# One list's pad ahead of the first tile's load, seven behind it on GpSimd; rows for the sum by their own load

## The chip, the cores and the metric

One core of one Trainium2 chip runs the whole program in one launch. The metric is the device time of the program in microseconds (us). The core's engines run their own instruction queues: TensorE (PE, with its weight loads as PEld), VectorE (DVE), ScalarE (ACT), GpSimd (POOL) and SyncE (SP, which here only issues transfers). They wait for one another by semaphores. A transfer (DMA) is issued by SP, ACT or POOL and carried out by 16 DMA engines that all queues share.

## The reference, cut to what matters

Attention over pooled keys and values feeds a dense layer (4608 tokens, 512 wide, 2048 inside), whose result feeds a mixture of eight experts. The change touches the expert part alone:

```python
skip_score = x @ w_skip
do_compute = skip_score > 0
out = x.copy()
xc = x[do_compute]
logits = xc @ w_gate
e_idx = np.argmax(logits, axis=1)
probs = softmax(logits)                      # sum + 1e-9 in the denominator
gate_w = probs[np.arange(len(xc)), e_idx]
for e in range(8):
    mask = e_idx == e
    h = np.maximum(xc[mask] @ w1[e], 0.0)    # 512 -> 1024
    y[mask] = gate_w[mask, None] * (h @ w2[e])
out[do_compute] = xc + y
```

How many tokens an expert gets is only known while the program runs.

## The kernel before

**First block.** Attention and the dense layer run in blocks of 384 tokens. As each block of the dense layer's second half is done, DVE scores its rows and finds for each row a place in `lists`, a DRAM array of eight regions, one per expert, with rows of 528 numbers: the 512 of x, the 8 logits less the largest, the token's number, and filler. POOL scatters the rows there, 128 at a time, by three indirect DMAs per block (`scatter`, L1569; the semaphore `scattered`). An expert's list ends at any row, and a tile takes 128 rows, so 128 pad rows whose token number is out of range are written behind the end of each list: `pad(eng, e)` loads the list's end into a register (L359) and issues one DMA of 264 KB (L360) from `pad_row`. `ends_ready` says that DVE has the ends. In this kernel SP issues the pads of lists 0 to 2 and ACT those of lists 3 to 7. SP then waits for pad 0, for the last store of y and for all scatters (L571), and loads the first tile's rows, `lists[0:P]`, into `e_rows` (L572).

**The barrier.** The first block ends with a barrier of all five engines (L296): each drains its own queue, then waits for POOL, which releases all. "The passage" is the time from the last dense matmul to the first expert matmul.

**Weights.** Each expert has eight pieces of 512 KB in fp32: four of w1 (`W1_PIECES`, 0 to 3) and four of w2 (`W2_PIECES`, 4 to 7). SP loads a piece into `e_raw[i]` (L285, L287), ACT copies it to its high part (`take_high`, L291), and DVE subtracts to get the low part (`take_low`, L294), so that three passes of matmuls give fp32 accuracy. There is one `e_raw` per piece, and the load of the next expert's piece waits for DVE's low part (`lo_done`). Two sets of split weights alternate between experts. Ahead of the barrier ACT splits expert 1's pieces 0 to 3, and DVE takes the low parts of 0 and 1.

**Second block.** Every engine runs a loop over the tiles of expert e (`tiles`, bounds in registers), then its share of the splits for later experts: ACT and DVE the W2 pieces of e+1 and the W1 pieces of e+2, eight in all. For a tile i, PE multiplies by w1 in two halves (`pe_h`, L1721), transposes the halves (`pe_hT`, L1713), transposes the next tile's rows (`pe_xT`, L1702), and multiplies by w2 (`pe_y`, L1732). ACT does the ReLU (`h_act`, L1759), the high parts (L1747, L1765), the exponentials of the logits (`e8`, L1768), and then a copy of the *next* tile's rows from `e_rows` to one of two slots of `e_kept` (L1752; `kept`, L1775 for the first tile), which holds them for the final sum. SP loads `e_rows` for tile i+2 (L1675) once that copy and PE's transposes are done. DVE copies the token numbers to `token_i` (L1803), adds gate * y to the kept rows of the tile before (`take_result`, L1805), takes the low parts (L1813, L1798), and works out the gate in three small steps: sum, add, reciprocal (L1820, L1822, L1824). POOL stores a tile's result by an indirect DMA (L1849), waits until it has landed, and gives DVE leave for the next one.

The code sets the order on each engine by hand.

Of the kernel before, what the change touches and what calls it, by code (L numbers as in the profile page):

```python
# [8 lines left out]
ALU = mybir.AluOpType  # L9
ACT = mybir.ActivationFunctionType  # L10
AX = mybir.AxisListType
# [149 lines left out]
def network(nc, q, k, v, w_in, w_out, w_skip, w_gate, w1, w2, out):  # L161
# [98 lines left out]
    e8 = exp_mem.put("e8", [P, NE])  # L260
    gate = exp_mem.put("gate", [P, 1])
# [12 lines left out]
    with ExitStack() as ctx:  # L274
# [18 lines left out]
        def take_low(e, i):  # L293
            return nc.vector.tensor_tensor(ew[e % 2][1][i][:], e_raw[i][:], ew[e % 2][0][i][:].bitcast(F32), ALU.subtract)  # L294

        with ExitStack() as banks:  # L296
# [34 lines left out]
            ends_ready, pad_turn, act_pad_turn, padded, bounds_chain = sem("ends_ready"), sem("pad_turn"), sem("act_pad_turn"), sem("padded"), sem("bounds_chain")  # L331
# [24 lines left out]

            def pad(eng, e):

                end = eng.value_load(ends[0:1, e:e + 1], min_val=e * REGION, max_val=e * REGION + TOKENS)  # L359
                return eng.dma_start(lists[bass.ds(end, P), :], pad_row[:])  # L360
# [4 lines left out]
            def _(sp):  # L365
# [201 lines left out]
                for e in range(1, 3):  # L567
                    pad(sp, e).then_inc(padded, 16)
# [347 lines left out]
            def _(act):  # L916
# [711 lines left out]
        with ExitStack() as banks:  # L1628
# [8 lines left out]
            xT_ready, kept = Count(sem("xT_ready"), 1), Count(sem("kept"), 1)  # L1637
# [4 lines left out]
            y_ready, e_done, result_ready = Count(sem("ey_ready"), 1), Count(sem("e_done")), Count(sem("result_ready"))  # L1642
            stored, sent = sem("e_stored"), Count(sem("e_sent"), 2)
            g_chain, store_turns, loads_over, cleared = sem("g_chain"), sem("store_turns"), sem("loads_over"), sem("cleared")
# [19 lines left out]
            def _(sp):  # L1664
# [4 lines left out]

                def load_tile(i):  # L1670
                    row = sp.value_load(list_rows[0:1, i:i + 1] if isinstance(i, int) else list_rows[0:1, bass.ds(i, 1)],
                                        min_val=0, max_val=(NE - 1) * REGION + TOKENS)
                    kept.wait(sp, i)
                    xT_ready.wait(sp, i)
                    sp.dma_start(e_rows[:], lists[bass.ds(row, P), :]).then_inc(e_rows_in, 16)  # L1675

# [202 lines left out]
```

## Time and profile before

| | |
|---|---|
| median of 3 runs | 1373.27 us (1369.97, 1373.27, 1373.37) |
| the profiled execution's own time | 1369.74 us |
| its span, first to last instruction | 1368.0 us |
| PE busy | 1310.6 us, 96% of the span |
| DVE, ACT, POOL busy | 52%, 37%, 17% |
| mean DMA rate over the span | 119 GB/s |

The span is what the trace covers; 1.7 us of the run's time lie around it. PE is busy in nearly every stretch, so time can only be won where PE stands still or where it is made to do less. In the rows, times are in us unless they say ns. A row of the timeline gives start, duration, engine, line, operation, output<-inputs, and in brackets how long the engine had been idle and who ended that. "SPq" and "POOLq" are an engine's sequencer, which issues DMAs and handles registers and semaphores.

### The profile page before, as it was taken

To read this page: it belongs to the slowest core of one execution; us is meant where nothing else is said; L and a number is where in the kernel's file an instruction comes from. 1 tells how busy PE (TensorE), PEld (TensorE's weight loads), DVE (VectorE), ACT (ScalarE), POOL (GpSimd) and SP (SyncE) were. 2 spreads that over 40 slices of the span, in tenths; PEclk is the share of its full clock that TensorE was granted. 3 is DMA by queue.
4 is the path that set the end of the run, shared out by engine and by line. 5 is a ranking of instruction groups with operands and counts; after the bars stand their busy time and mean duration, and the time that the engine had idled before them with its cause. 6 is when DMAs were issued, how large, how long until landed. Compare 5 with 4: busy or idle time off the path is not lost. (4 is left out here: it accounts for less than half of the span.)

```text
span 1368.0 us, 20173 instructions
## 1 busy us (share of the span) xinstructions
PE 1310.6 (96%) x6984; PEld 1129.9 (83%) x6984; DVE 717.3 (52%) x1748; ACT 499.6 (37%) x952; POOL 234.6 (17%) x214
## 2 busy tenths in 40 slices
PE   5899999999999999999999999999689999999997
PEld 4678888888888999999999999999567888888776
DVE  6845555455331227655577655676866222222833
ACT  4646545445353422222222222223355232223733
POOL 4934343141210200000000000000200000000000
PEclk9999999999999999999999999999889999999999
DMA  8754564544322660322102332021677111111821
GB/s 226 203 160 125 165 166 129 149 126 131 90 82 70 217 253 32 109 104 93 69 35 94 116 117 93 20 90 71 228 245 275 39 43 43 47 39 40 300 70 41
DMA packets 136033, 162.22 MB, mean 119 GB/s; under 512 B 45042, under 2 KB 90098, under 8 KB 135952
## 3 DMA queue, kind: packets, MB, share of 16 engines
q1 hardware_dynamic: 130112, 147.63, 34.2%
q0 software_dynamic: 5120, 12.19, 2.3%
q10 hardware_dynamic: 720, 1.35, 0.3%
q8 instruction: 47, 0.77, 0.2%
q14 instruction: 34, 0.28, 0.1%
HBM read 109.05 MB, written 56.98 MB: 121 GB/s over the span
## 5 line engine op out<-in xcount | busy, mean ns | idle before, releaser
L1229 DVE TENSOR_TENSOR g_lo<-g_full,g_hi 128x384 fp32r<-128x384 f32 x192 | 119.3, 621 | 279.3 <-ACT g_hi L1064 279.3
L767 PE MATMUL p_h<-x_hi,win_hi 128*128 128x384 f32 x768 | 264.3, 344 | 0.5 <-DVE x_lo L1224 0.5
L767 PE MATMUL p_h<-x_hi,win_lo 128*128 128x384 f32 x768 | 258.9, 337 | 0.0
L767 PE MATMUL p_h<-x_lo,win_hi 128*128 128x384 f32 x768 | 257.7, 336 | 0.0
L1062 ACT ACTIVATE g_full<-p_h 128x384 f32<-128x384 f32 x192 | 94.0, 490 | 415.7 <-PE p_h L767 415.5
L797 PE MATMUL p_y<-wout_hi,g_hi 128*128 128x512 f32 x576 | 230.9, 401 | 0.0
L797 PE MATMUL p_y<-wout_hi,g_lo 128*128 128x512 f32 x576 | 227.3, 395 | 0.0
L797 PE MATMUL p_y<-wout_lo,g_hi 128*128 128x512 f32 x576 | 226.7, 394 | 0.0
L1329 DVE CUSTOM_DVE_ANT_0 product<-rows,w_score 128x512 f32<-128x512 f32 x297 | 186.7, 688 | 0.0
L1732 PE MATMUL pe_y<-e,hT 128*128 128x512 f32 x672 | 170.1, 402 | 4.7 <-DVE hT L1813 4.7
L1721 PE MATMUL pe_h<-e,exT 128*128 128x512 f32 x672 | 169.1, 401 | 1.5 <-DVE exT L1798 1.5
L767 PEld LDWEIGHTS p_h<-x_hi,win_hi 128*128 128x128 f32 x768 | 144.4, 188 | 9.4 <-issue 1.9
L1721 PEld LDWEIGHTS pe_h<-e,exT 128*128 128x128 f32 x672 | 125.5, 190 | 29.3 <-issue 1.9
L767 PEld LDWEIGHTS p_h<-x_lo,win_hi 128*128 128x128 f32 x768 | 144.3, 188 | 5.8
L1732 PEld LDWEIGHTS pe_y<-e,hT 128*128 128x128 f32 x672 | 122.4, 189 | 30.5 <-DVE result L1805 5.9
L767 PEld LDWEIGHTS p_h<-x_hi,win_lo 128*128 128x128 f32 x768 | 144.0, 188 | 0.0
L797 PEld LDWEIGHTS p_y<-wout_hi,g_lo 128*128 128x128 f32 x576 | 108.0, 188 | 23.7
L797 PEld LDWEIGHTS p_y<-wout_hi,g_hi 128*128 128x128 f32 x576 | 108.3, 188 | 21.3 <-issue 4.2
L797 PEld LDWEIGHTS p_y<-wout_lo,g_hi 128*128 128x128 f32 x576 | 108.2, 188 | 17.5
L1569 POOL DMA_INDIRECT lists<-rows,place_i x36 | 36.3, 1009 | 481.1 <-DVE place_i L1374 434.7
L1813 DVE TENSOR_TENSOR hT<-pe_hT,hT 128x512 fp32r<-128x512 f32 x56 | 38.7, 691 | 114.7 <-ACT hT L1765 114.7
L1064 ACT ACTIVATE g_hi<-p_h 128x384 fp32r<-128x384 f32 x192 | 93.8, 489 | 0.0
(170 smaller groups left out, 1378.1 us busy)
## 6 DMA issues: line engine op xcount, KB each, us to landing
e_raw<-in_moe_w SPq DMA_DIRECT2D x64, 512.0 KB, 5.1
xT_hi<-x_hi SPq DMA_DIRECT2D x24, 384.0 KB, 3.4
xT_lo<-x_lo SPq DMA_DIRECT2D x24, 384.0 KB, 4.0
y_half<-y_sb SPq DMA_DIRECT2D x12, 768.0 KB, 4.1
x_hi<-xT_hi SPq DMA_DIRECT2D x12, 768.0 KB, 6.0
x_lo<-xT_lo SPq DMA_DIRECT2D x12, 768.0 KB, 7.6
rows<-y_half SPq DMA_DIRECT2D x12, 768.0 KB, 4.6
out<-rows SPq DMA_DIRECT2D x12, 768.0 KB, 3.6
```

Source lines behind the costliest of these rows:

```text
L767: last = nc.tensor.matmul(p_h[s % 2][:, 0:BT], win[pw][:, slot, ch * P:(ch + 1) * P], x[px][:, ch, cols], start=ch == 0 and i == 0, stop=c ...
L797: last = nc.tensor.matmul(p_y[:, j, :], g[s % G_RING][pg][:, j * P:(j + 1) * P], wout[pw][:, slot_of(f), :], start=f == first_f and i == 0 ...
L1062: nc.scalar.activation(g_full[s % 2][:], p_h[s % 2][:, 0:BT], ACT.Silu)
L1064: nc.scalar.activation(g[s % G_RING][0][:], p_h[s % 2][:, 0:BT], ACT.Silu).then_inc(g_hi_done, 1)
L1229: nc.vector.tensor_tensor(g[s % G_RING][1][:], g_full[s % 2][:], g[s % G_RING][0][:].bitcast(F32), ALU.subtract).then_inc(g_lo_done, 1)
L1329: nc.vector.tensor_tensor_reduce(out=product[:, i % 2, :], in0=rows[b % 2][:, j, 0:DM], in1=w_score[:, n, :], scale=1.0, scalar=0.0, op0=A ...
L1569: nc.gpsimd.indirect_dma_start(out=lists[:, :], out_offset=bass.IndirectOffsetOnAxis(place_i[:, j:j + 1], 0), in_=rows[b % 2][:, j, :], in ...
L1721: last = nc.tensor.matmul(p_h[:, half, :], exT[px][:, ch, :], w1_p(e, pw, ch, half), start=n == 0, stop=n == 3 * DC - 1)
L1732: last = nc.tensor.matmul(p_y[:], hT[ph][:, f, :], w2_p(e, pw, f), start=half == 0 and n == 0, stop=half == 1 and n == 11)
L1813: nc.vector.tensor_tensor(hT[1][:, half * 4:half * 4 + 4, :], p_hT[:, half], hT[0][:, half * 4:half * 4 + 4, :].bitcast(F32), ALU.subtract ...
```

## The change

1. **Pads.** SP issues the pad of list 0 alone in the first block. ACT issues none. POOL issues the pads of lists 1 to 7, behind the barrier and behind the landing of the first tile's rows, each with a semaphore of its own (`padded[e]`). SP waits for `padded[1]` before the load of tile 1 and for `padded[e + 2]` before the tile loop of expert e.
2. **Splits.** ACT splits expert 1's pieces 4 to 6 as well ahead of the barrier. DVE leaves piece 1's low part to the second block, where it stands between its two memsets and the first tile's `exT`, and takes the low part of piece 4 behind those of 2 and 3. After expert 0's tile this leaves five pieces to ACT and seven to DVE, where there were eight each.
3. **Rows for the sum.** ACT's copies of the rows (L1752, L1775) go. SP loads a tile's rows a second time, straight into `e_kept` (`load_kept`), behind the load of the tile after it.
4. **Gate and token.** ACT's exponential gives the sum by `accum_out`, and DVE's sum goes. POOL instead of DVE copies the token numbers.

```diff
@@ first block, SP, ACT, DVE @@
                 pad(sp, 0).then_inc(first_padded, 16)
-                for e in range(1, 3):
-                    pad(sp, e).then_inc(padded, 16)
                 sp.wait_ge(first_padded, 16)
...
                 for i in W1_PIECES:
                     take_high(act, 1, i)
-                act.wait_ge(ends_ready, 1)
-                act.sem_inc(act_pad_turn, 1)
-                for e in range(3, NE):
-                    pad(act, e).then_inc(padded, 16)
+                act.wait_ge(g_used, LAST + 1)
+                for i in W2_PIECES[:3]:
+                    take_high(act, 1, i)
...
                 first_low(FIRST_ORDER[7])
-                for i in range(2):
-                    dve.wait_ge(hi_done, i + 1)
-                    take_low(1, i).then_inc(lo_done, 1)
+                dve.wait_ge(hi_done, 1)
+                take_low(1, 0).then_inc(lo_done, 1)
@@ second block, SP @@
                 def load_tile(i):
...
-                    kept.wait(sp, i)
                     xT_ready.wait(sp, i)
                     sp.dma_start(e_rows[:], lists[bass.ds(row, P), :]).then_inc(e_rows_in, 16)
 
+                def load_kept(i):
+
+                    row = row_of(i)
+                    token_ready.wait(sp, i)
+                    e_done.wait(sp, i)
+                    result_ready.wait(sp, i)
+                    sp.sem_inc(kept_turns, 1)
+                    sp.dma_start(e_kept[:, bass.ds(i % 2, 1), :].rearrange("p a n -> p (a n)"), lists[bass.ds(row, P), :]
+                                 ).then_inc(kept_in, 16)
+
+                sp.dma_start(e_kept[:, 0, :], lists[0:P, :]).then_inc(kept_in, 16)
                 sp.wait_ge(lo_done, NR)
                 load_piece(sp, 1, FIRST_ORDER[NR - 1])
-                sp.wait_ge(padded, 16 * (NE - 1))
+                sp.wait_ge(padded[1], 16)
                 load_tile(1)
+
+                def load_next(i):
+                    load_tile(i + 2)
+                    load_kept(i + 1)
+
                 load_weights(2, W1_PIECES)
                 for e in range(NE):
-                    tiles(sp, e, lambda i: load_tile(i + 2))
+                    if e + 2 < NE:
+                        sp.wait_ge(padded[e + 2], 16)
+                    tiles(sp, e, load_next)
@@ second block, ACT @@
-                    result_ready.wait(act, i + 1)
+                    act.wait_ge(kept_in, 16 * i + 16)
+                    gate_taken.wait(act, i)
                     nc.scalar.activation(e8[:], e_kept[:, bass.ds(i % 2, 1), C_LOGIT:C_LOGIT + NE].rearrange("p a n -> p (a n)"),
-                                         ACT.Exp).then_inc(e_done.sem, 1)
-                    take_rows(i + 1)
+                                         ACT.Exp, accum_out=e_sum[:]).then_inc(e_done.sem, 1)
...
-                        for i in W2_PIECES:
+                        for i in W2_PIECES[3:] if e == 0 else W2_PIECES:
                             take_high(act, e + 1, i)
@@ second block, DVE @@
-                    nc.vector.tensor_copy(token_i[:], e_kept[:, bass.ds((i + 2) % 2, 1), C_TOKEN:C_TOKEN + 1].rearrange("p a n -> p (a n)"))
...
-                    nc.vector.reduce_sum(gate[:], e8[:], AX.X).then_inc(g_chain, 1)
...
-                    nc.vector.tensor_scalar(gate[:], gate[:], 1e-9, None, ALU.add).then_inc(g_chain, 1)
...
+                    nc.vector.tensor_scalar(gate[:], e_sum[:], 1e-9, None, ALU.add).then_inc(gate_taken.sem, 1)
...
+                take_lows(1, (1,))
                 low_xT(0)
                 dve.wait_ge(cleared, 3)
-                take_lows(1, W1_PIECES[2:])
+                take_lows(1, (2, 3, 4))
                 for e in range(NE):
                     tiles(dve, e, tile)
                     if e + 1 < NE:
-                        take_lows(e + 1, W2_PIECES)
+                        take_lows(e + 1, W2_PIECES[1:] if e == 0 else W2_PIECES)
@@ second block, POOL @@
-                nc.gpsimd.memset(e_kept[:], 0.0).then_inc(cleared, 1)
+                nc.gpsimd.memset(e_kept[:, 1, :], 0.0).then_inc(cleared, 1)
...
+                pool.wait_ge(e_rows_in, 16)
+                pool.sem_inc(others_turn, 1)
+                for e in range(1, NE):
+                    pad(pool, e).then_inc(padded[e], 16)
...
                 def tile(i):
+                    pool.wait_ge(kept_in, 16 * i + 16)
+                    nc.gpsimd.tensor_copy(token_i[:], e_kept[:, bass.ds(i % 2, 1), C_TOKEN:C_TOKEN + 1].rearrange("p a n -> p (a n)")
+                                          ).then_inc(token_ready.sem, 1)
+                    token_ready.wait(pool, i + 1)
                     result_ready.wait(pool, i + 2)
```

Where instructions stand in a row now. First ACT at the end of a tile of expert 0 and behind it; the numbers 04 to 07 are expert 1's high pieces 4 to 7, 00 those of expert 2. Before:

```order
L1765 ACTIVATE hT_179<-pe_hT 128x512
L1768 ISA
L1768 ACTIVATE e_173<-e_kept 128x8
L1750 ISA
L1752 ISA
L1752 ACTIVATE e_kept<-e_rows 128x528
L1658 REGISTER_ALU
L1658 COMPARE_AND_BRANCH
L291 ACTIVATE e_04_159<-e_raw_118 128x1024
```

And in the changed kernel:

```order
L1781 ACTIVATE hT_180<-pe_hT 128x512 [waits ey_ready,hT_ready]
L1783 ISA
L1785 ISA [waits gate_taken,kept_in]
L1785 ACTIVATE e_173,e_sum<-e_kept 128x8
L1657 REGISTER_ALU
L1657 COMPARE_AND_BRANCH
L292 ACTIVATE e_07_162<-e_raw_121 128x1024 [waits e_in7]
```

The copy of the rows between the exponential and the first split is gone, and the first split is piece 7 instead of piece 4.

Then SP in a tile's loop body of expert 0 and behind it. Before:

```order
L1671 TENSOR_LOAD list_rows
L1671 ISA x2
L72 REGISTER_ALU
L1675 ISA [waits xT_ready,kept]
L1675 DMA e_rows<-lists 128x528
L1658 REGISTER_ALU
L1658 COMPARE_AND_BRANCH
L287 DMA e_raw_118<-in_moe_w 128x2x512 [waits lo_done]
```

And in the changed kernel:

```order
L1676 ISA [waits xT_ready]
L1676 DMA e_rows<-lists 128x528
L1670 ISA
L1670 TENSOR_LOAD list_rows
L1670 ISA x2
L1685 ISA [waits result_ready,token_ready,e_done]
L1685 DMA e_kept<-lists 128x528
L1657 REGISTER_ALU
L1657 COMPARE_AND_BRANCH
L288 DMA e_raw_118<-in_moe_w 128x2x512 [waits lo_done]
```

A second load, with three waits of its own, now stands between the tile's load and the loads of the later experts' weights.

Last, POOL at the end of its seven pads and in a tile of expert 0, in the changed kernel; before, its tile held the store `out<-result,token_i` alone:

```order
L300 DMA lists<-pad_row 128x528
L1652 TENSOR_LOAD bounds
L1652 ISA x2
L1652 TENSOR_LOAD bounds
L1652 ISA x2
L1657 UNCONDITIONAL_BRANCH
L1657 ISA
L1865 ISA
L1865 COPY token_i<-e_kept 128x1
L72 REGISTER_ALU x2
L1870 DMA out<-result,token_i 4608x512
```

The token copy, for which SP's second load waits, stands behind all pads, and later behind the landing of the store before it.

## Rows read from the trace of the kernel before

**Rows 1.** Windows: length; busy by engine (instructions); granted PE clock, DMA share, GB/s.

```profile
985.00:990.00 5.00, 0.00 (x0) 0.00 (x0) 4.72 (x10) 0.54 (x1) 1.95 (x2) 0.50 0.97 365
...
1018.40:1032.90 14.50, 12.95 (x61) 10.17 (x60) 12.27 (x17) 10.98 (x15) 0.97 (x1) 1.00 0.86 305
1061.10:1073.60 12.50, 12.50 (x61) 10.21 (x60) 3.38 (x9) 3.51 (x7) 0.97 (x1) 1.00 0.14 43
```

**Rows 2.** Waits of TensorE in the second block: total us, times, longest.

```profile
PE pe_y L1732 <- DVE hT L1813: 4.7, 6, 0.8
```

**Rows 3.** The barrier, line L296: durations in ns (min/median/max), start times in us.

```profile
L296 DVEq DRAIN  x1: 3532/3532/3532, 988.5 to 988.5; - x1
...
L296 POOLq DRAIN  x1: 3013/3013/3013, 991.3 to 991.3; - x1
...
L296 SPq EVENT_SEMAPHORE  x1: 17/17/17, 994.5 to 994.5; - x1
```

**Rows 4.** Timeline of the passage.

```profile
984.69 3.29 SPq L360 DMA_DIRECT2D lists<-pad_row  x3
...
985.48 6.64 ACTq L360 DMA_DIRECT2D lists<-pad_row  x5
...
986.30 0.97 POOL L1569 DMA_INDIRECT lists<-rows,place_i  x1 [0.30 <-issue]
...
988.44 3.50 DVE L294 TENSOR_TENSOR e<-e_raw,e 128x1024 fp32r<-128x1024 f32 x3
991.20 0.34 SPq L572 DMA_DIRECT2D e_rows<-lists  x1
...
995.06 1.09 PE L1702 MATMUL pe_xT<-ident,e_rows 128*128 128x128 f32 x4 [13.43 <-PEq L296]
...
996.81 0.69 DVE L1798 TENSOR_TENSOR exT<-pe_xT,exT 128x512 fp32r<-128x512 f32 x1 [1.32 <-ACT exT L1747]
...
997.47 0.35 SPq L1675 DMA_DIRECT2D e_rows<-lists  x1
```

**Rows 5.** Scatters, line L1569, issue to landing: the last three, then the first 30.

```profile
DMA to landing us min/median/max: 2.8/3.8/4.8
...
DMA to landing us min/median/max: 2.1/2.7/4.8
```

**Rows 6.** Timeline of a one-tile expert, 1018.4 to 1034.5.

```profile
1020.03 1.18 PE L1732 MATMUL pe_y<-e,hT 128*128 128x512 f32 x4 [0.78 <-DVE hT L1813]
...
1022.17 0.20 ACT L1768 ACTIVATE e<-e_kept 128x8 f32 x1
1022.27 0.64 ACT L1752 ACTIVATE e_kept<-e_rows 128x528 f32 x1
...
1022.80 7.69 ACT L291 ACTIVATE e<-e_raw 128x1024 fp32r<-128x1024 f32 x8
...
1023.89 9.18 DVE L294 TENSOR_TENSOR e<-e_raw,e 128x1024 fp32r<-128x1024 f32 x8 [0.43 <-ACT e L291]
1025.14 3.77 SPq L287 DMA_DIRECT2D e_raw<-in_moe_w  x4
...
1032.97 0.15 DVE L1803 CAST token_i<-e_kept 128x1 uint32 x1
1033.04 0.75 DVE L1805 SCALAR_TENSOR_TENSOR result<-pe_y,gate,e_kept 128x512 f32<-128x512 f32 x1
```

**Rows 7.** Timeline behind expert 0's tile.

```profile
1009.39 9.18 DVE L294 TENSOR_TENSOR e<-e_raw,e 128x1024 fp32r<-128x1024 f32 x8 [0.43 <-ACT e L291]
...
1010.64 3.77 SPq L287 DMA_DIRECT2D e_raw<-in_moe_w  x4
```

**Rows 8.** POOL's first store, line L1849, issued at 1020.1: from issue to landing.

```profile
DMA to landing us min/median/max: 4.9/4.9/4.9
```

**Rows 9.** Four weight loads, line L285, 1029.7 to 1033.1: from issue to landing.

```profile
DMA to landing us min/median/max: 4.9/5.5/5.7
```

**Rows 10.** Timeline of POOL: a scatter beside DVE's low parts.

```profile
967.17 1.77 POOL L1569 DMA_INDIRECT lists<-rows,place_i  x1 [38.68 <-DVE place_i L1374]
```

More of the change, by code:

```diff
@@ L294, in take_low, with pad @@
             return nc.vector.tensor_tensor(ew[e % 2][1][i][:], e_raw[i][:], ew[e % 2][0][i][:].bitcast(F32), ALU.subtract)
+        def pad(eng, e):
+            end = eng.value_load(ends[0:1, e:e + 1], min_val=e * REGION, max_val=e * REGION + TOKENS)
+            return eng.dma_start(lists[bass.ds(end, P), :], pad_row[:])
         with ExitStack() as banks:
@@ L1635, in network @@
             p_y = ps("pe_y", [P, DM])
-            xT_ready, kept = Count(sem("xT_ready"), 1), Count(sem("kept"), 1)
+            xT_ready, kept_in, token_ready = Count(sem("xT_ready"), 1), sem("kept_in"), Count(sem("token_ready"), 1)
             xT_hi_done, xT_lo_done = Count(sem("xT_hi_done")), Count(sem("xT_lo_done"))
@@ L1640, in network @@
             hT_ready, hT_hi_done, hT_lo_done = Count(sem("hT_ready"), 2), Count(sem("hT_hi_done")), Count(sem("hT_lo_done"), 2)
-            y_ready, e_done, result_ready = Count(sem("ey_ready"), 1), Count(sem("e_done")), Count(sem("result_ready"))
+            y_ready, e_done, result_ready = Count(sem("ey_ready"), 1), Count(sem("e_done"), 1), Count(sem("result_ready"), 1)
+            padded, others_turn = [sem(f"padded{e}") for e in range(NE)], sem("others_turn")
             stored, sent = sem("e_stored"), Count(sem("e_sent"), 2)
-            g_chain, store_turns, loads_over, cleared = sem("g_chain"), sem("store_turns"), sem("loads_over"), sem("cleared")
+            gate_taken, g_chain, kept_turns, store_turns, loads_over, cleared = Count(sem("gate_taken"), 1), sem("g_chain"), sem("kept_turns"), sem("store_turns"), sem("loads_over"), sem("cleared")
             def w1_p(e, part, ch, half):
@@ L1689, in _ @@
                 sp.wait_ge(e_rows_in, 16 * last + 32)
+                sp.sem_inc(loads_over, 1)
+                sp.wait_ge(kept_in, 16 * last + 16)
                 sp.sem_inc(loads_over, 1)
@@ L1743, in _ @@
                 h_done.grant(act)
+                e_done.grant(act)
                 def high_xT(i):
@@ L1747, in high_xT @@
                     nc.scalar.activation(exT[0][:], p_xT[:], ACT.Copy).then_inc(xT_hi_done.sem, 1)
-                def take_rows(i):
-                    act.wait_ge(e_rows_in, 16 * i + 16)
-                    result_ready.wait(act, i)
-                    nc.scalar.activation(e_kept[:, bass.ds(i % 2, 1), :].rearrange("p a n -> p (a n)"), e_rows[:], ACT.Copy
-                                         ).then_inc(kept.sem, 1)
                 def tile(i):
@@ L1787, in _ @@
             def _(dve):
-                for s in (kept, hT_lo_done):
-                    s.grant(dve)
+                hT_lo_done.grant(dve)
+                gate_taken.grant(dve)
+                result_ready.grant(dve)
                 def take_lows(e, pieces):
```

21 lines of the change are left out of this document (9 added, 12 removed).

## The prediction

> **What bounds the kernel now.** I read first how each engine is busy in windows over the span, then what TensorE waits for in the second block, then the barrier and the timeline around it, last a cycle of a one-tile expert. PE is the bound nearly everywhere: a tile that stands alone takes 12.50 us, all of it PE busy [rows 1]. It stands still in two kinds of place.
>
> The first is the passage. PE's longest wait is 13.4 us, ended by the barrier [rows 4]. At the barrier DVE's drain ends at 992.0 (988.5 + 3.5), ACT has issued its last pad at 992.1, and POOL's drain is last, at 994.3: it begins at 991.3 and takes 3.0 us. Release is at 994.5 [rows 3, 4], PE's first transpose at 995.06 [rows 4]. What starts POOL's drain is the landing of its last scatter, issued at 986.30 and landed 4.8 us later, at 991.1; SP's load of the first tile's rows, issued at 991.20, waited for the same landing, and not for the pads as such [rows 4, 5]. So ACT's five pads are not last at the barrier in their issue. They matter as traffic: from 985 to 990 the DMA engines are 0.97 busy at 365 GB/s [rows 1]. The last three scatters took up to 4.8 us, the thirty before them 2.7 in the median [rows 5].
>
> The second is the six tiles that follow a group of eight splits. Such a cycle takes 14.50 us instead of 12.50 [rows 1], and PE shows six waits for DVE [rows 2]. One cycle, read round: PE starts `pe_y` at 1020.03; ACT comes to the exponential at 1022.17, to the copy of rows at 1022.27 and to its first split at 1022.80; DVE, idle for 0.43 us until that split is done, takes eight low parts in 9.18 us from 1023.89, then the token copy at 1032.97 and the result at 1033.04, and its next low part lets `pe_y` start 14.5 us after the last one [rows 6]. DVE's eight low parts, at 1.15 us each, are the body of the cycle. ACT's copy and DVE's small steps are its joints.
>
> **The pads.** Seven pads leave the stretch before the barrier. Behind them what is left of 984 to 990 is three scatters and one pad. I take the last scatter's landing at 2.7 us from issue, the median of the thirty, and keep 2.1 and 4.8 as ends [rows 5]. It then lands at 989.0, 2.1 us earlier. POOL's drain, kept at 3.0 us, ends at 992.2. What is late next: DVE, with one low part less (1.15 us), is drained at 990.9; ACT's three more splits, 1.05 us each behind the four it had, end near 988.5 in the room where it issued pads until 992.1 [rows 4]; SP's load of the first rows had 3.3 us to the release (991.2 to 994.5) and has 3.3 again (989.1 to 992.4). So POOL is still last. **Worth 2.1 us**, from 0 (landing unchanged) to 2.7.
>
> Behind the barrier the pads cost POOL time. No row shows a plain DMA issued by POOL. A pad was issued every 1.5 us by SP and every 1.6 by ACT [rows 4], an indirect one takes POOL 0.97 us plus 0.30 [rows 4], against 0.34 for SP's issue [rows 4]. A pad with its register load then takes between 1.3 and 2.6 us of POOL; I take 2.1, SP's 1.5 plus the 0.6 by which POOL's issue is longer. Counted in the clock of before, pad 1 goes out at 996 and lands by 999; SP's load of tile 1, before at 997.5 [rows 4], moves to 999.5 and lands by 1002.5, with some 2 us to spare: `pe_y`, before which PE turns tile 1's rows, starts 14.5 us ahead of 1020.03. Seven pads end near 1011, POOL's first token copy stands behind them, SP's second load behind that, and the weight loads of expert 2 behind that load: the first goes out at 1012 instead of 1010.6 [rows 7]. Those pieces are split from 1021 on, and a load takes 5.5 us at the worst median [rows 9]. I count nothing for this. The cover is gone when the last pad starts after about 1014; then each us more costs one us.
>
> The new low part of piece 1 takes 1.15 us on DVE ahead of `exT`, where it was idle for 1.3 us [rows 4]; nothing, or 0.2 us at most.
>
> **The splits.** Behind expert 0's tile DVE took eight low parts from 1009.39 [rows 7]. Now it takes seven: 1.15 us less. The first three have their high parts already, so DVE needn't wait for ACT: 0.35 us of the 0.43 are won, the rest goes to the end of its gate steps. ACT has five splits instead of eight and is free earlier too, but it runs beside the longer chain, and nothing is added for it. With 0.07 us for the token copy the next `pe_y` starts at 1018.45 instead of 1020.03. **Worth 1.6 us**, from 1.1 to the 2.0 at which PE itself is the bound (14.50 - 12.50).
>
> **Rows for the sum, gate and token.** In each of the other five cycles ACT's first split is 0.63 us behind the exponential's start and could be 0.1 behind it [rows 6]. But the exponential now also gives a sum. The trace has no such operation on ACT; I bound it by nothing and by 0.4 us (twice the exponential's own 0.20), and take 0.2, one more operation like it. On DVE the gate has two steps instead of three, about 0.2 us less, and can then take the first low part no more than some 0.35 us earlier. Token copy gone from DVE: 0.07. Sum per cycle 0.4, from 0.1 to 0.6. **Worth 2.0 us** for five, from 0.5 to 3.0. Plain tiles are PE-bound and don't change.
>
> What this adds: 264 KB per tile, and two hand-overs. POOL's store, issued at 1020.1, landed after 4.9 us [rows 8]; only then comes the token copy, only then SP's second load, about 7 us behind `pe_y` instead of the present 5.1 for the first weight load [rows 6]. SP's weight loads are paced by DVE, 1.13 us apart, but take only 0.4 us to issue, so they catch up by the fourth. The last of eight lands some 21.5 us behind `pe_y` and is split 23 us behind it. Traffic: eight pieces of 524 KB, two loads of rows and a store make 5.0 MB in 14.1 us, 355 GB/s, where before 4.7 MB took 14.5 at a share of 0.86 and a rate (305 in the window) that leaves some of it in the next one; the engines have shown 365 at 0.97 [rows 1]. That is close to full. I count nothing, and it is a rival below.
>
> One rule speaks against moving small work to POOL. At 967.17 a scatter took 1.77 us [rows 10] where the last one took 0.97 [rows 4]; DVE was then in a low part, with both inputs in SBUF. The Trainium skill says why, on the page SBUF — State Buffer, section Who interferes with whom: a DVE instruction with two SBUF inputs and a GpSimd instruction that reads SBUF exclude each other, and the later one waits for the whole of the other. This trace agrees for the scatter.
>
> **The sum.** 2.1 + 1.6 + 2.0 = 5.7 us. The profiled execution took 1369.74 us, so it would take 1364.0; it lies 3.5 us below the median of the three, 1373.27. I forecast against the median: 1367.6 us.
>
> **Rivals.** *POOL and DVE hold each other up.* The token copy of each tile falls into DVE's low parts, 6 to 7 us behind `pe_y`. If it holds DVE for its own length, 0.2 us by the token copy's 0.15 on DVE [rows 6], and DVE's chain is the cycle, half of what the five cycles gain is lost: 1.0 us of 2.0, and 1368.6. Against it: a copy that is the later one waits itself and hurts nobody. Chance 0.15.
>
> *The scatter's landing doesn't shorten.* Of the thirty earlier ones one also took 4.8 us with no pad near [rows 5]. Then the barrier is released as late as before, and 3.6 us remain: 1369.7. Against it: the DMA engines are full in just that stretch [rows 1]. Chance 0.12.
>
> *The transfers become the bound of the one-tile cycles.* If 5.0 MB don't fit into 14.1 us the five cycles stay at 14.5: 3.7 us remain, 1369.6. Chance 0.10.
>
> *Slower: the pads hold up SP on POOL.* Mechanism: POOL's seven pads, its first token copy, SP's second load, the weight loads of experts 2 and 3, and ACT's and DVE's splits behind them. It decides from 2.6 us a pad (the last then starts after 1014). At 4.5 us a pad the chain is late by 7 x 4.5 - 18 = 13.5 us, and the kernel takes 1367.6 + 13.5 = 1381. For it: `ends` took ACT long to read while transfers were heavy, since its pads came 1.6 us apart although the issue itself takes 0.4 [rows 4]. Against it: even with POOL's slower issue that makes 2.1. Chance 0.08.
>
> **How the numbers follow.** The forecast has 0.55, with gains of 4.2 to 7.7 us. A measurement of this kernel can tell about 0.3%, 4.1 us. Faster by more: the forecast and the first rival, less a tenth of it for their lower ends, 0.68. Within: the second and third rival and that part, 0.24. Slower by more: 0.08. The range runs from the largest gain against the lowest run of before, 1369.97 - 7.7 = 1362.3, to the smallest gain of the middle rivals, 2.3 us against the median, 1371.0. It leaves out the slower rival and a tenth for both ends.
>
> **What would show it.** In the changed kernel: POOL's last scatter landing at 989.0 and the release of the barrier near 992.4; between that and the second tile no wait of PE for rows; the second `pe_y` 23.9 us behind the release, instead of 25.5; the five later cycles at 14.1 us; the pads on POOL 2.1 us apart; the first weight load of expert 2 at 19 to 20 us behind the release. The prediction is wrong if POOL's drain grows, if the cycles stay at 14.5 or the pads take more than 2.6 us each.

## The result, and the profile after

The changed kernel takes 1367.19 us, median of 11 runs (1365.1 to 1369.83), the kernel before 1373.27, also of 11: ratio 0.9962, 95% interval 0.9953 to 0.9971, so 4.0 to 6.5 us less. The profiled execution took 1367.11 us, with a span of 1365.5; it is only 2.6 us shorter than the profiled execution of before (1369.74). Both are single executions, and the last scatter of the first block was issued at 986.30 us before and at 988.43 now: the changed kernel comes to the passage 2.1 us late. The change does nothing there: the same matmuls run 0.6 us earlier than before at 35 us of the span and 2.1 us later at 67 us, and they stay 2.12 us later up to the passage. So distances from that scatter on are what compares.

Timeline of the passage in the kernel after, answering to [rows 4]:

```profile
986.83 0.38 SPq L300 DMA_DIRECT2D lists<-pad_row  x1
...
988.43 0.98 POOL L1567 DMA_INDIRECT lists<-rows,place_i  x1 [0.30 <-issue]
...
991.23 0.35 SPq L572 DMA_DIRECT2D e_rows<-lists  x1
...
995.24 1.09 PE L1723 MATMUL pe_xT<-ident,e_rows 128*128 128x128 f32 x4 [11.48 <-PEq L303]
...
996.38 0.60 POOL L300 DMA_DIRECT2D lists<-pad_row  x1 [1.24 <-issue]
...
1001.25 0.35 SPq L1676 DMA_DIRECT2D e_rows<-lists  x1
...
1005.10 0.54 POOL L300 DMA_DIRECT2D lists<-pad_row  x1 [1.50 <-issue]
...
1006.39 1.17 PE L1753 MATMUL pe_y<-e,hT 128*128 128x512 f32 x4
```

Landings of the last three scatters in the kernel after, against 2.8/3.8/4.8 in [rows 5]:

```profile
DMA to landing us min/median/max: 2.7/2.8/3.0
```

POOL's drain at the barrier, L303, and at the program's end, L1626, in the kernel after (ns, min/median/max, and start):

```profile
L303 POOLq DRAIN  x1: 3016/3016/3016, 991.3 to 991.3; - x1
...
L1626 POOLq DRAIN  x1: 2927/2927/2927, 1362.3 to 1362.3; - x1
```

and the one at the end in the kernel before:

```profile
L1628 POOLq DRAIN  x1: 2351/2351/2351, 1365.4 to 1365.4; - x1
```

The passage did what was forecast: from the last scatter's issue to PE's first transpose 6.81 us instead of 8.76. The seven pads start 1.45 us apart. But the first tile's `pe_y` comes 11.15 us behind that transpose, where it was 10.47 before. And the drain at the very end is 0.58 us longer.

Timeline of a one-tile cycle in the kernel after, answering to [rows 6]:

```profile
1019.28 1.17 PE L1753 MATMUL pe_y<-e,hT 128*128 128x512 f32 x4 [0.19 <-DVE hT L1826]
...
1021.42 0.20 ACT L1785 ACTIVATE e<-e_kept 128x8 f32 x1
1021.52 0.19 ACT L1785 ACTIVATION_READ_ACCUMULATOR e<-e_kept 128x1 f32 x1
...
1021.61 7.68 ACT L292 ACTIVATE e<-e_raw 128x1024 fp32r<-128x1024 f32 x8
...
1022.71 9.17 DVE L295 TENSOR_TENSOR e<-e_raw,e 128x1024 fp32r<-128x1024 f32 x8 [0.20 <-ACT e L292]
...
1027.02 0.37 POOL L1865 CAST token_i<-e_kept 128x1 uint32 x1 [6.57 <-issue]
1027.73 0.36 SPq L1685 DMA_DIRECT2D e_kept<-lists  x1
1028.31 1.93 SPq L288 DMA_DIRECT2D e_raw<-in_moe_w  x4
...
1033.29 0.47 PE L1753 MATMUL pe_y<-e,hT 128*128 128x512 f32 x1 [0.73 <-DVE hT L1826]
```

The cycle is 14.01 us instead of 14.50. ACT's first split starts 0.19 us behind the exponential's start, it was 0.63; DVE's first low part follows it. SP, whose second load waits for the token copy, issues that load 8.45 us behind `pe_y` and then all weight loads back to back. They pile up. Landings of four of them in the cycle shown (line L286, against 4.9/5.5/5.7 in [rows 9]):

```profile
DMA to landing us min/median/max: 8.8/9.3/10.0
```

ACT's last split in the next cycle, from the timeline:

```profile
1042.62 1.06 ACT L292 ACTIVATE e<-e_raw 128x1024 fp32r<-128x1024 f32 x1 [0.24 <-DMA e_raw<-in_moe_w]
```

The last weight load lands 23.3 us behind `pe_y` (1042.59), and ACT waited 0.24 us for it. That is the edge.

**The sum in the two traces.** Passage -1.95, first tile +0.67, group behind it -1.61 (12.89 instead of 14.50), five cycles of 14.00 to 14.02 us -2.45, end +0.58: -4.76 us. With the 2.13 us by which the first block was late that leaves 2.63, and the two executions differ by 2.63 (their spans by 2.5).

### The profile page after: what moved, and what is told of

Its sections match the earlier page's. It is cut to its first block and busy times, and to the rows that moved or that the text cites. A ratio compares the mean times of both kernels' runs of the same rounds, so it can differ in the third digit from the quotient of the medians.

```text
span 1365.5 us, 20344 instructions
## 1 busy us (share of the span) xinstructions
PE 1311.6 (96%) x6984; PEld 1131.1 (83%) x6984; DVE 710.8 (52%) x1691; ACT 487.0 (36%) x951; POOL 244.8 (18%) x249
```

## The experiments

Times "against before" are ratios to runs of the kernel before on the same chip, with 95% intervals. Every trace was also read at the same marks; the table shows them in us. "Cycles" are the five one-tile cycles behind the group of the first tile. The last column is the time from PE's start behind the barrier to the place where its granted clock was back at 1.00.

| kernel | scatter to PE's start | PE's start to first pe_y | to second pe_y | cycles | last drain | PE's start to full clock |
|---|---|---|---|---|---|---|
| before | 8.76 | 10.47 | 14.50 | 14.50 | 2.35 | 5.7 |
| changed | 6.81 | 11.15 | 12.89 | 14.00 | 2.93 | 7.2 |
| pads_only | 6.65 | 10.50 | 14.49 | 14.50 | 2.92 | 5.8 |
| rows_only | 9.01 | 10.45 | 14.04 | 14.01 | 2.35 | 5.7 |
| pads_and_splits | 6.66 | 11.48 | 13.16 | 14.49 | 2.92 | 7.9 |
| pads_and_rows | 7.04 | 11.42 | 14.04 | 14.01 | 2.93 | 7.8 |
| busy_passage | 11.80 | 10.38 | 12.90 | 14.01 | 2.93 | fell anew, back at 5.8 |
| pads_by_sync | 6.64 | 10.48 | 12.89 | 14.01, one 16.32 | 2.35 | 5.7 |
| early_token | 6.65 | 11.04 | 12.90 | 14.01 | 2.92 | 6.9 |
| gpsimd_low | 6.66 | 11.04 | 16.93 | 19.2 to 21.7 | 2.92 | 6.9 |
| sync_and_token | 6.80 | 11.33 | 12.90 | 14.01 | 2.35 | 7.6 |
| gpsimd_low_ahead | 6.65 | 10.94 | 12.48 | 15.1 to 15.9 | 2.35 | 6.7 |
| busy_tensor | 8.27 | 9.63 | 12.89 | 14.01 | 2.35 | back ahead of it |
| busy_shorter | 6.67 | 8.80 | 13.79 | 14.01 | 2.35 | never fell |

**pads_only**: the kernel before, with item 1 of the change.

```diff
-                for e in range(1, 3):
-                    pad(sp, e).then_inc(padded, 16)
...
-                for e in range(3, NE):
-                    pad(act, e).then_inc(padded, 16)
...
+                pool.wait_ge(e_rows_in, 16)
+                for e in range(1, NE):
+                    pad(pool, e).then_inc(padded[e], 16)
```

> The kernel before with the pads alone moved: one ahead of the first tile's load, seven by GpSimd behind the barrier; splits and rows as before. Theory (the pads' descriptors held the last scatter): last scatter lands 2.7 us after its issue instead of 4.8, from its issue to TensorE's first instruction behind the barrier 6.8 us instead of 8.8, cycles stay 14.50 us. The time falls by 2.0 us if the 0.7 us that the first tile lost in the trace of the changed kernel (its pe_y 11.15 us behind TensorE's start instead of 10.47) was chance, by 1.3 us if the pads' transfers beside that tile cause it. Rival (the short landing was chance, and it was the emptier passage that helped in no way): landing 4 to 5 us, 8.8 us, time within 0.5 us of before.

1371.28 us; 0.9995 against before (0.9986 to 1.0004). The last three scatters landed in 2.7/2.8/3.0 us and PE started 2.1 us sooner behind the last of them. In rows_only, where the pads stand as before, the landings are 2.8/4.4/4.9. Over all traces the last scatter landed in 2.7 to 3.1 us in the twelve with moved pads, and in 4.8 and 4.9 us in the two without. So the pads' traffic did hold the last scatter. The drain at the end takes 0.57 of the 2.1 us back, and here the first tile took nothing. The 1.5 us that this leaves lie inside the interval, as does nothing at all.

**rows_only**: the kernel before, with items 3 and 4.

```diff
-                    take_rows(i + 1)
...
+                    load_kept(i + 1)
```

> The kernel before with the rows for the sum loaded by their own DMA, the exp that sums, and the token's copy by GpSimd; pads and splits as before. Theory (ScalarE's first split starts 0.43 us earlier behind the exp, and DVE's token copy of 0.06 us is gone): one-tile cycles 14.01 us instead of 14.50, five of them 2.4 us less; passage as before (scatter 4.8 us, 8.8 us to TensorE's start), eight splits ahead of the second pe_y, 14.5 us from the first tile's. Rival (weight transfers bound the cycles, since the load for the sum holds SP until GpSimd has copied the token): the weight loads come back to back, and the second and third cycle stay above 14.2 us; time 0.5 to 1.5 us less than before.

1370.3 us; 0.9987 (0.9978 to 0.9997). All cycles are 14.0 us, the one behind expert 0 too, though the loads came back to back. The rival's mechanism was there, but its price wasn't: the cycles had just enough room.

**pads_and_splits** and **pads_and_rows**: the changed kernel without items 3 and 4, and the changed kernel without item 2. Of the second, against the changed kernel:

```diff
-                for i in W2_PIECES[:3]:
-                    take_high(act, 1, i)
```

> The changed kernel with the rows for the sum copied by ScalarE as before. Theory (terms add up): 2.0 us of the passage and 1.6 us of the eighth split: 3.6 us less than before, or 2.9 if the first tile loses 0.7; second pe_y 12.9 us behind the first tile's instead of 14.5; the other cycles 14.50. Rival (the splits in the passage hold the barrier: ScalarE or DVE drain last): the gain of the eighth split comes back at the barrier, release 0.5 to 1.6 us later than with the pads alone, 2 us less than before in all.

> The changed kernel without the additional splits in the passage. Theory: 2.0 us of the passage and 5 x 0.49 us of the cycles, 4.4 us less than before (3.8 if the first tile loses 0.7); six cycles instead of five at most gain, as the second pe_y comes 14.0 us behind the first tile's: then 0.5 more, 4.9. The first tile's loss tells whether it is ScalarE and DVE idling in the passage (no split there: loss larger) or the pads' transfers (same loss). Rival: the splits are worth nothing, and the time equals the changed kernel's, 6.1 us less than before.

1369.92 us, 0.9982 (0.9973 to 0.9991), and 1367.44 us, 0.9970 (0.9958 to 0.9982). The splits don't hold the barrier (6.66 us). They are worth 1.15 us beside the new rows (14.04 to 12.89), one low part, and 1.33 beside the old ones, where 1.6 was expected. The first tile lost 1.0 us in both, so neither ACT's idling nor the splits cause it.

What does is seen when rows_only and pads_and_rows are laid side by side. Windows of PE (length, busy, granted clock, DMA share, GB/s) in rows_only, then in pads_and_rows:

```profile
981.00:1001.00 20.00, 4.82 (x15) 0.50 0.84 294
1001.50:1006.00 4.50, 4.50 (x25) 1.00 0.91 362
```

```profile
981.00:1001.00 20.00, 6.79 (x20) 0.50 0.66 227
1001.50:1006.00 4.50, 4.50 (x26) 1.00 0.98 354
```

PE's first transpose in the timeline of rows_only, then of pads_and_rows:

```profile
995.65 1.09 PE L1724 MATMUL pe_xT<-ident,e_rows 128*128 128x128 f32 x4 [13.68 <-DMA e_rows<-lists]
```

```profile
993.49 1.09 PE L1721 MATMUL pe_xT<-ident,e_rows 128*128 128x128 f32 x4 [11.71 <-PEq L303]
```

PE stood idle in the passage, and the clock was at its lower level (1.2 GHz) from 981 in both. PE began again 2.16 us sooner in the second, and the clock still came back at the same place, between 1001.0 and 1001.5. What was won in front of the first tile was in part spent at half clock: its `pe_y` is 1.18 us sooner (1004.91 against 1006.09), not 2.16.

All eleven traces with an idle TensorE in the passage bear this out, by the table. Where the clock was back 5.7 to 5.8 us behind PE's start, the first `pe_y` came 10.45 to 10.50 us behind that start; at 6.7 to 7.2 us it came after 10.94 to 11.15, at 7.6 to 7.9 us after 11.33 to 11.48. That is about 0.45 us for each us more at the lower level, whatever else a kernel changed.

**busy_passage**: the changed kernel; TensorE multiplies in the passage.

```diff
+                def keep_busy(n):
+                    for _ in range(n):
+                        nc.tensor.matmul(p_h[1][:, 0:P], ident[:], ident[:], start=True, stop=True)
...
+                keep_busy(12)
                 rank(NB - 1)
+                keep_busy(70)
```

> The changed kernel with TensorE given work in the passage: 12 multiplications of ident by itself (128x128, into a bank that nobody reads) ahead of the last ranking product and 70 behind it. Theory (the granted clock of 0.50 that met the first tile for 5.7 to 7.9 us in all traces so far belongs to the idle passage, and it is what gives back a part of an earlier release): the clock stays 1.00 through the passage, pe_xT's four go 0.11 us apart instead of 0.22, the first pe_y comes 10.5 - 2.9 = some 7.6 to 8 us behind TensorE's start instead of 10.5 to 11.5, and the time falls by 3 us against the changed kernel, if DVE's and ScalarE's steps of that tile allow it (1.5 if they take over). Rival (the clock at 0.50 has another cause than TensorE's idleness): the clock falls at the same place and the time stays; if the added work lasts beyond the barrier, the start comes later by the same amount, up to 5 us slower.

1371.83 us; 0.9992 (0.9983 to 1.0001). 70 were too many: PE's start went 5.0 us back, to 11.80 us behind the scatter. That hides what the clock is worth. And the clock was 1.00 through the passage, but fell right behind the 2.3 us in which PE has little to do, since it waits for `exT`, so that it still met the first tile. Windows of busy_passage:

```profile
986.00:1000.00 14.00, 14.00 (x126) 1.00 0.30 109
1000.80:1003.10 2.30, 0.63 (x4) 1.00 0.77 207
1003.30:1006.50 3.20, 3.20 (x8) 0.50 0.83 328
```

**pads_by_sync**: the changed kernel, pads by SP behind the barrier.

```diff
-                for e in range(1, NE):
-                    pad(pool, e).then_inc(padded[e], 16)
...
+                sp.wait_ge(e_rows_in, 16)
+                for e in range(1, 5):
+                    pad(sp, e).then_inc(padded[e], 16)
                 sp.wait_ge(padded[1], 16)
                 load_tile(1)
+                for e in range(5, NE):
+                    pad(sp, e).then_inc(padded[e], 16)
```

> The changed kernel with the seven pads issued by SyncE behind the barrier (four ahead of the second tile's load, three behind it) instead of GpSimd. Theory (the 0.58 us by which GpSimd's drain at the program's end grew, 2.93 instead of 2.35 us in all four traces with its pads, comes from its having issued plain transfers): the last drain is back at 2.35 us, the rest as in the changed kernel: 0.6 us less than that. The pads on SP cost 0.9 us each, the second tile's load moves by under 1 us, nobody waits. Rival (the drain has to do with the token's copy or the longer program): drain stays 2.9, time stays.

1368.25 us; 0.9970 (0.9959 to 0.9981). The drain is back at 2.355 us. But the third cycle took 16.32 us. The chain that ended last there, start, us and what:

```profile
1031.59 0.77 SPq L286
1032.36 0.04 issue
1032.40 10.41 DMA e_raw<-in_moe_w
1042.82 0.02 issue
1042.84 0.28 ACT e L292
```

The last weight load landed 24.3 us behind `pe_y` (1042.82 against 1018.48), 1.0 us beyond the 23.3 of the changed kernel, and the cycle lost 2.3 us. The lateness alone makes 1.0 of it. PE waited 2.08 us for ACT, which had been held by that load, and then the granted clock fell, as it had not behind the 1.06 us that PE waits there in the changed kernel. Timeline of pads_by_sync, then a window of its PE:

```profile
1044.78 0.74 PE L1740 MATMUL pe_hT<-ident,h_act 128*128 128x128 f32 x4 [2.08 <-ACT h_act L1781]
1045.19 3.32 PE L1748 MATMUL pe_h<-e,exT 128*128 128x512 f32 x7
```

```profile
1045.20:1048.60 3.40, 3.40 (x12) 0.50 0.93 308
```

The seven `pe_h` took 3.32 us, where they take 1.9 at full clock: that is the rest. So a weight transfer can bound a cycle, as the third rival of the prediction had it, and the changed kernel is one microsecond away from it. Whether the volume is the cause, as that rival had it too, the next run tells.

**early_token**: the changed kernel; the next tile's token is copied to a tile of its own right behind a store's issue.

```diff
+                    nc.gpsimd.tensor_copy(token_i[:], token_next[:]).then_inc(token_moved, 1)
...
                         in_offset=None, bounds_check=past, oob_is_err=False).then_inc(stored, 16)
+                    take_token(i + 1)
                     pool.wait_ge(stored, 16 * i + 16)
```

> The changed kernel with the token of the next tile copied by GpSimd into a second small tile right behind a store's issue, not behind its landing, so that SP's load for the sum need not wait for that landing. Theory (SP's load for the sum, 8.5 and 9.6 us behind pe_y in the second and third cycle, holds the eight weight loads, which then come back to back and land last 0.24 us too late): the load goes 2.3 to 2.6 us behind pe_y, right behind the exp; the weight loads follow DVE's pace, 1.13 us apart; landings 5 to 6 us instead of up to 11.4; the chain that ended last shows no weight transfer. Time 0 to 0.3 us less, since the cycles were hardly bound by it. Rival (the transfers' volume is the cause): landings stay above 8 us and the chain keeps its transfer.

1367.16 us; 0.9960 (0.9946 to 0.9973). SP's queue in that cycle, from the timeline:

```profile
1022.52 0.36 SPq L1687 DMA_DIRECT2D e_kept<-lists  x1
1024.45 3.78 SPq L289 DMA_DIRECT2D e_raw<-in_moe_w  x4
1028.99 3.74 SPq L287 DMA_DIRECT2D e_raw<-in_moe_w  x4
```

and the landings of the loads on L287:

```profile
DMA to landing us min/median/max: 5.2/5.5/5.8
```

The same bytes, paced by DVE again, land in 5.5 us instead of 9.3. The queueing was the hand-over's doing, not the volume's. The last one lands 18.4 us behind `pe_y` (1038.18 against 1019.77). The time can't be told from the changed kernel's, as the theory had it.

**gpsimd_low**: early_token; GpSimd takes the low part of piece 5 behind each expert's tiles.

```diff
                     tiles(pool, e, tile)
+                    if e + 1 < NE:
+                        pool.wait_ge(hi_done, NR * e + BY_POOL + 1)
+                        nc.gpsimd.tensor_tensor(...)
```

> The kernel early_token with one of the eight low parts of each expert from the second on (piece 5) made by GpSimd: 128x1024, at the 1.38 to 1.50 us of its 128x512 rows some 2.9 us. Theory (the cycle of an expert with one tile is DVE's eight low parts of 1.14 us, and the two engines work side by side): cycles 14.0 - 1.1 = 12.9 us (ScalarE's eight splits end 0.1 us ahead of that, so no less), the group of seven behind the first tile becomes one of six: 6 x 1.1 = 6.6 us less than early_token. Rival (DVE's and GpSimd's two-operand work on SBUF exclude each other, as the Trainium skill, SBUF — State Buffer, Who interferes with whom, states): DVE stands still for GpSimd's 2.9 us, cycles 14.0 - 1.1 + 2.9 = 15.8 us, up to 10 us slower; half-way, a DVE low part beside it takes 1.14 + some tenths and the gain shrinks accordingly.

1412.58 us; 1.0293 (1.0279 to 1.0307). It tested neither theory: the part stood behind a store whose result comes a tile later. Waits of PE in gpsimd_low (us in total, times, longest):

```profile
PE pe_y L1763 <- POOL e L1898: 32.7, 7, 5.9
```

**sync_and_token**: pads_by_sync and early_token together.

> The changed kernel with pads_by_sync and early_token together. Theory: the drain at the end 2.35 us instead of 2.93, and the third cycle, which took 16.3 us in pads_by_sync because its last weight load landed 1 us too late, back at 14.0 us, since the loads follow DVE's pace again; 0.6 us less than the changed kernel, and 1.5 less than pads_by_sync. Rival (that the third cycle of pads_by_sync has to do with the pads on SP's queue itself): one of the cycles stays above 14.5 us. The first tile: 10.5 to 11.5 us behind TensorE's start, as in all so far.

1366.38 us; 0.9962 (0.9949 to 0.9975). No cycle is above 14.02 us, the last drain takes 2.355: the 16.32 us came of the loads' pile-up, with the fall of the clock behind it.

**gpsimd_low_ahead**: sync_and_token with the part ahead of the last tile's store.

```diff
+                    if e:
+                        with pool.Fori(first - 1, end - 1) as i:
+                            tile(i)
                     if e + 1 < NE:
                         pool.wait_ge(hi_done, NR * e + BY_POOL + 1)
```

> sync_and_token with piece 5's low part by GpSimd, this time put ahead of the store of an expert's last tile and not behind it: in gpsimd_low it stood behind that store, whose result comes only in the next tile, so each pe_y waited a cycle for it (16.9 to 21.7 us); the part itself took 2.33 us. It is written for expert 0 having one tile. Theory (side by side, DVE's 1.14 us per part unchanged): cycles 14.0 - 1.1 = 12.9 us, five of them and the first group of six: 6.5 us less than sync_and_token. Rival (the exclusion that the Trainium skill, SBUF — State Buffer, Who interferes with whom, states): one of DVE's parts beside it takes 1.14 + up to 2.33 us, cycles 14.0 - 1.14 + 2.33 = 15.2 us, 6 to 7 us slower.

1376.75 us; 1.0031 (1.0019 to 1.0042), cycles of 15.1 to 15.9 us; from the last scatter to the end the trace is 7.8 us longer than that of sync_and_token, where the rival had 6 to 7. GpSimd's part in the timeline of gpsimd_low_ahead:

```profile
1024.61 2.50 POOL L1903 TENSOR_TENSOR e<-e_raw,e 128x1024 fp32r<-128x1024 f32 x1 [5.70 <-ACT e L293]
```

DVE's low parts there (ns, min/median/max), then in sync_and_token:

```profile
L296 DVE TENSOR_TENSOR e<-e_raw,e x57: 1209/1217/3440, 965.0 to 1354.6; 128x1024 fp32r<-128x1024 f32 x57
```

```profile
L296 DVE TENSOR_TENSOR e<-e_raw,e x64: 1212/1220/1233, 962.9 to 1343.7; 128x1024 fp32r<-128x1024 f32 x64
```

DVE's part that came after GpSimd's had begun took 3.44 us, 2.22 more than the rest: DVE stood still until GpSimd was done. The Trainium skill, SBUF — State Buffer, Who interferes with whom, says that a DVE instruction with two SBUF inputs and a GpSimd instruction that reads SBUF contend by an exclusive lock, and that the order of issue decides who waits. This trace agrees: six more of DVE's parts took 2.70 to 3.44 us, one beside each of GpSimd's other six, and here it was DVE that waited.

**busy_tensor** and **busy_shorter**: sync_and_token with TensorE kept busy, 6 multiplications ahead of the last ranking product and 44 behind it, then 36; in the second one pad fewer ahead of the second tile's load.

```diff
                 transpose_rows(0)
+                for _ in range(7):
+                    nc.tensor.matmul(p_idle[:], ident[:], ident[:], start=True, stop=True)
```

> sync_and_token with TensorE given work in the passage again, this time as much as fits: 6 multiplications of ident by itself ahead of the last ranking product, 44 behind it (10 us at the 0.227 us that one took in busy_passage, where 70 took 15.9 us and ended 5.2 us behind the barrier's other engines) and 7 between the transposes of the first tile and its pe_h. Theory (the low clock is that of an idle TensorE, it costs the first tile): TensorE's drain ends at or ahead of GpSimd's, its start stays 6.6 to 6.8 us behind the last scatter's issue; the granted clock is 1.00 all along, the 17 pe_h take 3.94 us instead of 5.6 to 6.3, the first pe_y comes 8.2 to 8.8 us behind TensorE's start: 2 to 2.5 us less than sync_and_token. Rival (DVE's and ScalarE's steps bound the first tile, or the clock falls anyway): first pe_y at 10.3 or more, as in busy_passage (10.38), no gain.

> busy_tensor with 36 multiplications behind the last ranking product instead of 44, and three of SP's pads ahead of the second tile's load instead of four. In busy_tensor TensorE's drain ended at 995.88, its start came 8.3 us behind the last scatter's issue instead of 6.8, and the first pe_y waited 1.0 us more for the second tile's rows (e_rows landing at 1005.9). Theory (both are costs of how it was put, not of the busy TensorE): the start goes back to 6.7 us, the rows land 1.2 us earlier against it, the first pe_y comes 8.6 to 9.0 us behind TensorE's start, in all 17.3 to 17.7 us behind the last pe of the first block's scatter issue instead of 17.9 (busy_tensor: 1006.28 - 988.38) and 18.1 (sync_and_token): wait, by those rows 15.3 to 15.7 us instead; 2.2 to 2.6 us less than busy_tensor. Rival (the eight fewer leave a gap in which the clock falls again, and it meets the first tile): granted clock 0.50 at pe_h, first pe_y 10.4 or more behind the start, and the time that of sync_and_token.

1364.83 us, 0.9946 (0.9932 to 0.9959), with PE's start still 8.27 us behind the scatter and its first `pe_y` 9.63 behind that; then 1362.82 us, 0.9934 (0.9920 to 0.9947), the fastest here. From the last scatter to the end of the trace busy_tensor is only 0.3 us shorter than sync_and_token, where 2 to 2.5 were expected: its gain in the first tile went into the late start. busy_shorter is 1.8 us shorter by that measure; the rest by which its median lies lower is not shown to be its doing. (The sums in the last expectation run from the scatter: 15.3 to 15.7 us expected, 15.47 measured.) Windows of PE in busy_shorter:

```profile
981.00:992.00 11.00, 8.56 (x76) 1.00 0.65 240
992.70:1001.50 8.80, 8.60 (x49) 1.00 0.71 247
```

Its timeline, the first `pe_h` and a split of ACT:

```profile
995.09 4.22 PE L1757 MATMUL pe_h<-e,exT 128*128 128x512 f32 x17
...
1007.25 1.06 ACT L293 ACTIVATE e<-e_raw 128x1024 fp32r<-128x1024 f32 x1 [2.29 <-DMA e_raw<-in_moe_w]
```

The clock never fell, and the 17 `pe_h` took 4.22 us where the changed kernel took 6.29. The first `pe_y` comes 2.5 us sooner behind PE's start than in sync_and_token. 0.9 us of it went into a new wait: ACT splits sooner than the weights land, and the second `pe_y` comes 13.79 us behind the first.

## Why the prediction was right, and where it wasn't

The forecast of 1367.6 us (1362.3 to 1371.0) stands beside 1367.19, and the class with the largest chance, faster by over 0.3%, came by a little (0.38%, 0.29 to 0.47). Its sum was 5.7 us. The traces give its own terms 6.0, and two that it lacked take 1.25 back, so that 4.8 us are shown. That the time itself was met to 0.4 us is therefore in part luck: the two medians lie 6.1 us apart, and no term is shown for what goes beyond 4.8; the place at which the first block happens to end moves single executions by 2 to 3 us.

- **Passage, 2.1 us**: 1.95 in the pair, 1.7 to 2.1 in the other traces with moved pads, but for busy_passage and busy_tensor, where TensorE's own added work came last. The landing of 2.7 us, POOL's drain of 3.0 and POOL as the last at the barrier came as written. What failed is the step that took an earlier release for an earlier first tile. The row of windows showed a clock of 0.50 in the passage [rows 1], and I read it as idleness only. The earlier start lengthened the time at the lower clock behind it, and 0.67 us were lost in the changed kernel, 0 to 1.0 elsewhere. With the longer drain at the end that makes the 1.25 us. The sign that the second `pe_y` comes 23.9 us behind the release therefore failed: it came after 24.8.
- **Pads on POOL, 2.1 us each**: they took 1.45, near the lower bound. (In the fourth rival 2.6 us a pad is where the seventh pad ends at 1014, 996 + 7 x 2.6; it starts then at 1011.6. Nothing hung on it.) SP's load of tile 1 came 6.8 us behind the release, where 7.1 was said. The first w2 load of expert 2 came 15.6 us behind it, not 19 to 20, since all pads were out sooner. Nobody waited in either case. That a longer drain at the program's end comes with them, 2.92 to 2.93 us in all seven traces with plain pads on POOL and 2.35 in all seven without, wasn't thought of: I followed POOL's queue to its last pad and no further.
- **Splits, 1.6 us**: 1.61, but its parts are 1.15 for the low part and 0.46 for the cycle's own gain, which item 3 brings to this group too (pads_and_rows: 14.04). By the splits alone 1.15 to 1.33.
- **Rows, gate, token, 0.4 us a cycle**: 0.49. ACT's reading of its sum took 0.19 us, as bounded, and half of it lies beside the exponential. All of the 0.43 of ACT's joint was won, and 0.06 by the token copy.
- **The loads for the sum**: "they catch up by the fourth" was wrong. SP's second load went 8.5 and 9.6 us behind `pe_y`, not 7: in the cycle shown POOL's store landed 5.9 us after its issue and not 4.9, and then POOL took 1.7 us for the registers of its next loop before the copy, which the sum had left out. All eight loads followed back to back and the last landed at 23.3, not 21.5. (With a catch-up the prediction's own figures give 18.5 and not 21.5: 5.1 + 7 x 1.13 for the issue of the last, and 5.5 to land. That is what early_token then showed, 18.4.) The room of 23 us was used up. The cycles kept their gain with nothing to spare, not with the margin that I gave them, and pads_by_sync fell off.
- **Rivals.** The first, that the token copy holds DVE, fell: POOL waited (0.37 and 1.07 us for a copy of 0.19), the cycles are 14.00. The scatter's landing shortened in every trace with moved pads. But pads aren't all that can hold a scatter: the three issued between 967 and 971 us, which [rows 5] leaves out, took 4.2 to 5.8 us to land before and 4.6 to 6.0 after, with no pad near. SP was never held for long by POOL's pads. The transfers as the bound were nearer than their 0.10, though by the order of the loads and not by their volume.

What stays open: why the time between the fall of the clock and its return doesn't follow PE's restart. It alone decides how much the first tile loses. In pads_only and pads_by_sync, whose first tiles lost nothing, the clock fell 4.6 and 4.7 us ahead of the last scatter, in the nine other traces with an idle passage 5.6 to 7.1 us ahead of it. Why GpSimd's plain transfers lengthen its last drain but not the one at the barrier wasn't tried.

## What to carry to other kernels

An earlier release after an idle passage is worth only what the first work behind it does with it: look at the granted clock there, and if TensorE has nothing to do, give it something that ends before the barrier does. When a load is hung on a hand-over between two other engines, ask what stands behind it in its queue: the loads behind it lose their pace and land in a heap, even if the bytes are the same. And where a piece of work is moved to another engine, follow that engine's queue to the end of the program.

## What the runs showed of the hardware that I hadn't expected

The clock came back at the same place with PE's start 2.16 us apart (rows_only, pads_and_rows). In the middle of the one-tile cycles it fell behind a wait of 2.08 us of PE (pads_by_sync), and not behind one of 1.06 (the changed kernel). Weight loads of 512 KB took 5.5 us in the median when paced and 9.3 when issued back to back, in the same cycle. GpSimd took 2.50 us for a 128x1024 difference that DVE does in 1.22, and DVE stood still for it. GpSimd's last drain took 2.35 us, or 2.92 when it had issued plain transfers. And the first block ends in one of two places whatever the kernel: the last scatter's issue was at 986.1 to 986.6 us in five traces and at 988.2 to 989.3 in the other nine. In the pair, and in pads_only, pads_and_splits, pads_by_sync and early_token against before, the distance arises between 35 and 85 us and then stays. Seven of the nine late traces and none of the five others show the clock at its lower level for a while between 52 and 69 us, but pads_only and pads_by_sync are late without it, so why is open. The runs of the kernel before lie mostly near 1370 and near 1373 us too, so that a pair of single executions can mislead by half of what this change brings.
